# Whole-unit levels and shifted steps in an attention stage, and a first expert summed without its weight

## The chip, the cores and the metric

One core of one Trainium2 chip. The metric is the device time of one execution in microseconds; lower is better.

## The reference

Three stages, one after the other:

```python
for t in range(S):                       # linear attention with complex decay, B=4, H=8, S=768, D=48
    new_re = ar*S_re - ai*S_im           # a is first scaled to a magnitude of at most 0.999
    new_im = ar*S_im + ai*S_re
    S_re, S_im = new_re + k_t v_t^T, new_im
    y[t] = q_t^T S_re
h = x @ w_in                             # 3072 x 384 -> 2048, a rational function of h, then back to 384
x = (P(h) / (Q(h) + 1e-6)) @ w_out
P = exp(logits - logits.max())           # 8 experts; logits = x @ w_gate
for _ in range(8):                       # balance rows and columns
    P /= P.sum(1, keepdims=True) + 1e-9
    P /= P.sum(0, keepdims=True) + 1e-9
    P *= N / E
out = sum over e of P[:, e:e+1] * (relu(x @ w1[e]) @ w2[e])
```

All inputs and results are float32.

## The kernel before

**Attention** runs in eight units of four heads each. A unit has three streams, each written as a generator that every engine runs for itself (`natural`, `unit` and `tail`). `natural(u+1)` prepares the next unit: magnitudes (ScalarE squares, logarithms and exponentials, VectorE products), running products of the decays in groups, a scan over the segments, the products with q and k, and the transposes (TensorE L307, ScalarE copies them out, L616) of decay, q and k into a layout with time along the free dimension. `unit(u)` makes the 128x128 triangular attention blocks by levels: six small levels (sizes 0, 1, 2, 4, 8, 16, in 32x32 blocks, TensorE L355) and two large ones (32 and 64, L368). On each level TensorE multiplies the blocks, VectorE then scales q and k in place by the decay products of that size (`update`, a multiplication recorded at L425), and copies the level's entries under a mask (`copy_predicated`, L554). The next level's blocks need the scaled values. Each level is done in two halves of 96x1536. After the last level VectorE forms the totals of the next unit's decays. `tail(u-1)` finishes the unit before: k is turned back (`k_natural`, L381, copied by ScalarE), TensorE forms chunk states (L391), VectorE chains them (`state`), TensorE makes y from blocks and states in four parts (L406, L408), and ScalarE and VectorE split y into a rounded part and a rest (`y_high`, `y_low`).

The order on each engine is set by `woven`: after each step of `unit`, so many steps of `natural` and of `tail` follow, as two lists say, the same on all engines:

```python
WEAVE_NATURAL = (1, 1, 2, 2, 2, 3, 3, 3, 3, 3, 3, 3, 1)
WEAVE_TAIL = (2, 2, 1, 1, 1, 1, 1, 1, 1, 1, 1)
```

An engine runs its instructions in that order and waits by semaphores. PSUM is used in rings: three banks for the level blocks, two for transposes (a turn needs ScalarE's copy of the turn but one before), two for chunk states and y parts together (a y part needs VectorE's `y_low` of the part but one before). SP issues loads a unit or two ahead, each after `k_turned` of the next unit, and the stores of y after its last `y_low`.

**Feed forward** (L801 to L803 with L860 to L937) is not touched.

**Experts.** Each of 8 experts is done in two halves of 512 of its 1024 hidden columns, so there are 16 halves; a half runs over six tiles of 512 tokens. An "up" tile is four groups of nine matmuls (`three` with its three products of high and low parts, L801 to L803), from each of which ScalarE takes the positive part (L1114) and VectorE the rest (`hidden_low`, L1076). A "down" tile is four groups of twelve matmuls; VectorE multiplies each by the token's weight for the expert and adds it to `acc` (L1082). Down tile n follows up tile n+1. At the start of the stage TensorE makes the logits and turns them (L994); POOL clears `acc` and reduces the maximum over partitions (L1119 to L1123); ScalarE takes the exponentials (L1104); then VectorE balances the weights in eight steps, each of which needs a sum over partitions from TensorE (L1017). TensorE has one such sum behind each of its first eight up groups, and waits there for VectorE.

Of the kernel before, what the change touches and what calls it, by code (L numbers as in the profile page):

```python
# [14 lines left out]
P = 128  # L15
# [38 lines left out]
WEAVE_NATURAL = (1, 1, 2, 2, 2, 3, 3, 3, 3, 3, 3, 3, 1)  # L54
WEAVE_TAIL = (2, 2, 1, 1, 1, 1, 1, 1, 1, 1, 1)
# [31 lines left out]
def woven(main, natural, tail):  # L87

    for k, _ in enumerate(main):
        for steps, other in ((WEAVE_NATURAL, natural), (WEAVE_TAIL, tail)):  # L90
            for _ in range(steps[min(k, len(steps) - 1)]):
                next(other, None)
    for other in (natural, tail):
        for _ in other:
            pass


def build(nc, io, tables=None):
# [81 lines left out]
    with ExitStack() as st:  # L180
# [120 lines left out]
        def tensor_attention():  # L301
# [41 lines left out]
            def unit(u):  # L343
# [3 lines left out]
                for li, size, half in small_blocks():  # L347
                    if li:
                        pe.wait_ge(V.sem, V.at("scaled", u, half, li - 1))
                    wait_block_bank(u, nb)  # L350
                    out = block_bank(u, nb)
                    for n in range(HCH):
                        for j in range(CH // SUB):
                            s0 = (half * HCH + n) * CH + j * SUB
                            ins = pe.matmul(out[j * SUB:(j + 1) * SUB, n * SUB:(n + 1) * SUB],  # L355
                                            kt[:, s0:s0 + SUB], qt[:, s0:s0 + SUB], start=True, stop=True, tile_position=(0, j * SUB))
                    ins.then_inc(T.sem, T.tick("blocks", u, nb))
                    nb += 1
                    yield
                for size, half, runs in large_blocks():  # L360
                    pe.wait_ge(V.sem, V.at("scaled", u, half, 5 + (size == 64)))
# [9 lines left out]
                    yield  # L371

            def tail(u):
                kt, qt = KT[u % 2], QT[u % 2]
                pe.wait_ge(V.sem, V.at("scaled", u, 1, 7))
# [10 lines left out]
                for c in range(NCH - 1):  # L386
# [7 lines left out]
                    if c % 2:  # L394
                        yield
                pe.wait_ge(A.sem, A.at("diagonal_copied", u))
                for g, c0, n_c, i in Y_PARTS:
                    wait_sum_bank("y_low", u, i)
                    for c in range(c0, c0 + n_c):
# [10 lines left out]
                        if c % 2:  # L410
                            if c == c0 + n_c - 1:
                                ins.then_inc(T.sem, T.tick("y", u, i))
                            yield
# [4 lines left out]
            for u in range(NU):  # L418
                woven(unit(u), natural(u + 1) if u + 1 < NU else iter(()), tail(u - 1) if u else iter(()))
# [3 lines left out]
        def vector_attention():  # L423
# [94 lines left out]
            def update(u, half, size, li):  # L518

                lo, n = half * HN, HN // (2 * size)  # L520
                tl = tot[size][:, lo // size:(lo + HN) // size].rearrange("p (n u) -> p n u", u=2)[:, :, ::-1]
                kq = KQ[u % 2][:, lo:lo + HN]
                if size == 1:
                    kq = bass.AP(kq.tensor, kq.offset, [list(kq.ap[0]), [HU * S + 1, 2], [2, n]])
                    tt(kq, kq, tl.rearrange("p n u -> p u n"), ALU.mult, "scaled", u, half, li)
                else:
                    kq = bass.AP(kq.tensor, kq.offset, [list(kq.ap[0]), [2 * size, n], [HU * S + size, 2], [1, size]])
                    tt(kq, kq, tl.unsqueeze(3).broadcast_to([HD2, n, 2, size]), ALU.mult, "scaled", u, half, li)
# [9 lines left out]
            def unit(u):  # L538
                nb = 0
                ve.wait_ge(A.sem, A.at("component", u, N_G - 1))  # L540
                for li, size, half in small_blocks():
                    ve.wait_ge(T.sem, T.at("blocks", u, nb))
                    if size == 0:
                        q = QT[u % 2][:, halves[half]]
                        tt(q, q, MT[:, halves[half]], ALU.mult, "scaled", u, half, li)
                    else:
                        ve.wait_ge(V.sem, V.at("scaled", u, half, li - 1))
                        update(u, half, size, li)
                    c0 = half * HCH
                    if li:  # L550
                        ve.wait_ge(V.sem, V.at("blk", u, nb - 2))
                    elif u:
                        ve.wait_ge(A.sem, A.at("diagonal_copied", u - 1))
                    ve.copy_predicated(blk[:, c0:c0 + HCH, :], masks[:, li, :].unsqueeze(1).broadcast_to([P, HCH, SUB]),  # L554
                                       block_bank(u, nb)[:, 0:HCH * SUB].rearrange("p (n t) -> p n t", t=SUB)).then_inc(V.sem, V.tick("blk", u, nb))
                    nb += 1
                    yield
                for size, half, runs in large_blocks():
                    li = 6 + (size == 64)
                    ve.wait_ge(T.sem, T.at("blocks", u, runs[-1][0]))  # L560
                    ve.wait_ge(V.sem, V.at("scaled", u, half, li - 1))
                    update(u, half, size, li)
                    yield
# [5 lines left out]
            def tail(u):  # L569
                yield  # L570
                for c in range(NCH - 1):
# [12 lines left out]
                    if c % 2:  # L584
                        yield
                for g, c0, n_c, i in Y_PARTS:
                    for _ in range(n_c // 2):
                        yield
# [17 lines left out]
            for u in range(NU):  # L606
                woven(unit(u), natural(u + 1) if u + 1 < NU else iter(()), tail(u - 1) if u else iter(()))
# [3 lines left out]
        def scalar_attention():  # L611
# [9 lines left out]
            def natural(u):  # L621
# [26 lines left out]
                if u:  # L648
                    ac.wait_ge(V.sem, V.at("scaled", u - 1, 1, 1))
# [18 lines left out]
            def unit(u):  # L668
                for _ in small_blocks():
                    yield  # L670
                for size, half, runs in large_blocks():
# [7 lines left out]
                    yield  # L679
# [5 lines left out]
            def tail(u):  # L685
# [4 lines left out]
                for c in range(NCH - 1):  # L690
                    if c % 2:
# [3 lines left out]
                for g, c0, n_c, i in Y_PARTS:  # L695
                    for _ in range(n_c // 2):
                        yield
# [7 lines left out]
            for u in range(NU):  # L705
                woven(unit(u), natural(u + 1) if u + 1 < NU else iter(()), tail(u - 1) if u else iter(()))
# [256 lines left out]
    with ExitStack() as st:  # L963
# [22 lines left out]

        def tensor_experts():
# [9 lines left out]
            balanced = 0  # L997
            for u in range(HALVES):
# [3 lines left out]
                for what, n in up_tiles():  # L1002
                    hb = n % 2
                    if what == "up":
                        for f in range(NFH):
# [9 lines left out]
                            if balanced < SINKHORN:  # L1015
                                pe.wait_ge(V.sem, V.at("column_sums", balanced))
                                pe.matmul(bank[7][:, 256:256 + E], ones[:, :], colv[:, :], start=True, stop=True).then_inc(  # L1017
                                    T.sem, T.tick("column_sums", balanced))
                                balanced += 1
                    else:  # L1020
                        pe.wait_ge(V.sem, V.at("hidden_low", u, n, NFH - 1))
                        for t in range(PT):
                            ts = slice(t * P, (t + 1) * P)
                            if u or n:
                                pe.wait_ge(V.sem, V.at("added", *divmod(tile_of(u, n) - 1, NTT), t))
                            elif t == 3:
                                pe.wait_ge(V.sem, V.at("balanced"))
                            for f in range(NFH):
                                ins = three(bank[4 + t][:, 0:D], Hh[hb][:, f, ts], Hl[hb][:, f, ts], W2h[i][:, f, :], W2l[i][:, f, :],
                                            f == 0, f == NFH - 1)  # L1030
                            ins.then_inc(T.sem, T.tick("down", u, n, t))

        def vector_experts():
# [11 lines left out]
            def balance():  # L1045
                lg = bank[7][:, 0:NT * E]
                ve.wait_ge(T.sem, T.at("logits_turned"))
                ve.reduce_max(small[:, 7:8], lg, AX_X).then_inc(V.sem, V.tick("row_max"))
                ve.wait_ge(A.sem, A.at("exponential"))
                ve.wait_ge(G.sem, G.at("acc_cleared"))  # L1050
# [16 lines left out]
            next(balancing)  # L1067
            for u in range(HALVES):
                e = u // 2
                for what, n in up_tiles():  # L1070
                    hb = n % 2
                    if what == "up":
                        for f in range(NFH):
                            next(balancing, None)
                            ve.wait_ge(A.sem, A.at("hidden_high", u, n, f))
                            ve.scalar_tensor_tensor(out=Hl[hb][:, f, :], in0=bank[f][:, :], scalar=0.0, in1=Hh[hb][:, f, :].bitcast(F32),  # L1076
                                                    op0=ALU.max, op1=ALU.subtract).then_inc(V.sem, V.tick("hidden_low", u, n, f))
                    else:
                        for t in range(PT):
                            row = acc[:, n * PT + t, :]  # L1080
                            ve.wait_ge(T.sem, T.at("down", u, n, t))
                            ve.scalar_tensor_tensor(out=row, in0=bank[4 + t][:, 0:D], scalar=Pw[:, n * PT + t, e:e + 1], in1=row,  # L1082
                                                    op0=ALU.mult, op1=ALU.add).then_inc(V.sem, V.tick("added", u, n, t))
# [3 lines left out]
        def scalar_experts():  # L1087
# [8 lines left out]
            for n in range(NTT):  # L1096
# [4 lines left out]
            ac.wait_ge(G.sem, G.at("max"))  # L1101
            ac.mul(small[:, 9:10], small[:, 8:9], -1.0).then_inc(A.sem, A.tick())
            ac.wait_ge(A.sem, A.n)
            ac.activation(Pw[:, :, :].rearrange("p n e -> p (n e)"), bank[7][:, 0:NT * E], ACT.Exp, bias=small[:, 9:10]).then_inc(  # L1104
                A.sem, A.tick("exponential"))
            for u in range(HALVES):
                for what, n in up_tiles():
                    hb = n % 2
                    if what == "up":
                        for f in range(NFH):  # L1110
# [3 lines left out]
                            ac.activation(Hh[hb][:, f, :], bank[f][:, :], ACT.Relu).then_inc(A.sem, A.tick("hidden_high", u, n, f))  # L1114
                    elif n == 1 and u + 1 < HALVES:
# [32 lines left out]
        gpsimd_experts()  # L1148
# [30 lines left out]
```

## Time and profile before

| | us |
|---|---|
| median of 3 runs (2940.82 to 2942.50) | 2941.44 |
| the profiled execution | 2940.09 |
| its span in the profile | 2938.8 |
| attention, from the first level of unit 0 to the last y_low (about) | 800 |
| one inner attention unit | 105.86 |
| the last unit, first level's scaling to last level's | 52.73 |
| experts, first up group to first down group | 37.96 |

Busy shares over the whole span are means over stages with different limits, so the stages are read one by one: a window of one attention unit, of the last unit and of the start of the experts. In each the question is which engine is busy throughout, and for what the others wait.

### The profile page before, as it was taken

To read this page: it belongs to the slowest core of one execution; us is meant where nothing else is said; L and a number is where in the kernel's file an instruction comes from. 1 tells how busy PE (TensorE), PEld (TensorE's weight loads), DVE (VectorE), ACT (ScalarE), POOL (GpSimd) and SP (SyncE) were. 2 spreads that over 40 slices of the span, in tenths; PEclk is the share of its full clock that TensorE was granted. 3 is DMA by queue.
4 is the path that set the end of the run, shared out by engine and by line. 5 is a ranking of instruction groups with operands and counts; after the bars stand their busy time and mean duration, and the time that the engine had idled before them with its cause. 6 is when DMAs were issued, how large, how long until landed. Compare 5 with 4: busy or idle time off the path is not lost.

```text
span 2938.8 us, 49949 instructions
## 1 busy us (share of the span) xinstructions
PE 2448.5 (83%) x22046; PEld 2160.4 (74%) x22046; DVE 1618.7 (55%) x2473; ACT 900.9 (31%) x1421; POOL 258.0 (9%) x199
## 2 busy tenths in 40 slices
PE   1365355455477999998999999999999999999999
PEld 1254344344375888866998999899999999999998
DVE  7877877878757988865333333333333333333333
ACT  3143133224227988871112111211111111111111
POOL 0000000000004666550000000000000000000000
PEclk8566666666668999999999999999999999999999
DMA  2001101201115000001000000000000000000001
GB/s 73 4 34 58 44 16 58 79 2 58 37 51 174 1 1 1 1 22 43 1 22 22 2 21 22 22 1 22 22 22 1 22 22 22 1 22 22 1 11 54
DMA packets 62279, 82.02 MB, mean 28 GB/s; under 512 B 27504, under 2 KB 44144, under 8 KB 62064
## 3 DMA queue, kind: packets, MB, share of 16 engines
q1 hardware_dynamic: 62064, 78.83, 8.3%
q8 instruction: 174, 2.85, 0.4%
q14 instruction: 41, 0.34, 0.0%
HBM read 64.67 MB, written 14.16 MB: 27 GB/s over the span
## 4 chain that ended last, share of the span: by engine, by line
PE 68%; DVE 2%; ACT 1%; issue 1%; DMA 1%; POOL 0%; SPq 0%; ACTq 0%; DVEq 0%; POOLq 0%
PE bank L801 22%; PE bank L803 22%; PE bank L802 22%; PE bank L355 1%; DVE KQ L425 0%; PE bank L391 0%; PE bank L368 0%; PE bank L406 0%; DMA Wg<-in_moe_w_gate 0%; POOL gl L937 0%; DVE W L425 0%; ACT AT L616 0%; PE bank L307 0%; PE bank L408 0%; DMA entry<-in_moe_w_out 0%
## 5 line engine op out<-in xcount | busy, mean ns | idle before, releaser
L1114 ACT ACTIVATE Hh<-bank 128x512 fp32r<-128x512 f32 x384 | 229.7, 598 | 1314.9 <-PE bank L803 1314.9
L1076 DVE SCALAR_TENSOR_TENSOR Hl<-bank,Hh 128x512 fp32r<-128x512 f32 x384 | 265.6, 692 | 520.5 <-ACT Hh L1114 520.2
L1082 DVE SCALAR_TENSOR_TENSOR acc<-bank,Pw,acc 128x384 f32<-128x384 f32 x384 | 237.2, 618 | 506.6 <-PE bank L803 506.6
L803 PE MATMUL bank<-W2h,Hl 128*128 128x384 f32 x1536 | 514.1, 335 | 0.0
L801 PE MATMUL bank<-W2h,Hh 128*128 128x384 f32 x1536 | 514.0, 335 | 0.0
L802 PE MATMUL bank<-W2l,Hh 128*128 128x384 f32 x1536 | 513.6, 334 | 0.0
L803 PE MATMUL bank<-x_rest,W1l 128*128 128x512 f32 x960 | 374.8, 390 | 0.0
L802 PE MATMUL bank<-x_rest,W1h 128*128 128x512 f32 x960 | 374.6, 390 | 0.0
L801 PE MATMUL bank<-x_rest,W1h 128*128 128x512 f32 x960 | 373.9, 389 | 0.0
L801 PEld LDWEIGHTS bank<-W2h,Hh 128*128 128x128 f32 x1536 | 288.3, 188 | 3.1
L802 PEld LDWEIGHTS bank<-W2l,Hh 128*128 128x128 f32 x1536 | 288.3, 188 | 3.1
L803 PEld LDWEIGHTS bank<-W2h,Hl 128*128 128x128 f32 x1536 | 288.2, 188 | 0.0
L425 DVE TENSOR_TENSOR KQ<-KQ,TOT 96x1536 f32<-96x1536 f32 x96 | 168.0, 1750 | 87.6 <-PE bank L355 30.8
L931 POOL TENSOR_TENSOR uq<-uq,ab 128x512 f32<-128x512 f32 x96 | 124.4, 1296 | 998.4 <-DVE p L860 899.1
L803 PEld LDWEIGHTS bank<-x_rest,W1l 128*128 128x128 f32 x960 | 180.1, 188 | 37.7
L802 PEld LDWEIGHTS bank<-x_rest,W1h 128*128 128x128 f32 x960 | 180.2, 188 | 36.3
L801 PEld LDWEIGHTS bank<-x_rest,W1h 128*128 128x128 f32 x960 | 180.3, 188 | 36.0
L355 PEld LDWEIGHTS bank<-KQ 96*32 96x32 f32 x9216 | 115.9, 137 | 66.9 <-issue 50.6
L355 PE MATMUL bank<-KQ 96*32 96x32 f32 x9216 | 127.9, 224 | 43.9 <-issue 34.9
L307 PE MATMUL bank<-ident,QK 128*96 128x128 f32 x384 | 64.0, 317 | 119.6 <-DVE QK L425 110.9
L307 PEld LDWEIGHTS bank<-ident,QK 128*96 128x96 f32 x384 | 46.0, 143 | 131.3 <-DVE QK L425 111.9
L937 POOL TENSOR_TENSOR gl<-p,gh 128x512 fp32r<-128x512 f32 x96 | 125.1, 1304 | 51.9 <-ACT gh L923 51.9
(160 smaller groups left out, 3610.1 us busy)
## 6 DMA issues: line engine op xcount, KB each, us to landing
entry<-in_moe_w SPq DMA_DIRECT2D x32, 768.0 KB, 5.5
x_rest<-x_store SPq DMA_DIRECT2D x10, 768.0 KB, 8.0
entry<-in_a_re SPq DMA_DIRECT2D x8, 576.0 KB, 3.9
entry<-in_a_im SPq DMA_DIRECT2D x8, 576.0 KB, 5.0
entry<-in_q SPq DMA_DIRECT2D x8, 576.0 KB, 6.6
K<-in_k SPq DMA_DIRECT2D x8, 576.0 KB, 7.7
Vs<-in_v SPq DMA_DIRECT2D x8, 576.0 KB, 6.2
x_store<-yh SPq DMA_DIRECT2D x16, 288.0 KB, 3.4
```

Of the source, the lines that this page charges most:

```text
L307: ins = pe.matmul(out[0:HD2, t * P:(t + 1) * P], SOURCE[name][:, 4 * i + t, :, :].rearrange("p c d -> p (c d)"), ident[:, :], is_transpose ...
L355: ins = pe.matmul(out[j * SUB:(j + 1) * SUB, n * SUB:(n + 1) * SUB], kt[:, s0:s0 + SUB], qt[:, s0:s0 + SUB], start=True, stop=True, tile_p ...
L425: ve.tensor_tensor(out, a, b, op).then_inc(V.sem, V.tick(*name))
L801: pe.matmul(out, ah, bh, start=first, stop=False)
L802: pe.matmul(out, ah, bl, start=False, stop=False)
L803: return pe.matmul(out, al, bh, start=False, stop=last)
L931: po.tensor_tensor(uq_b[:, f % 2, :], uq_b[:, f % 2, :], ab_b[:, f % 2, :], ALU.mult).then_inc(G.sem, G.tick("q", f))
L937: po.tensor_tensor(gl_b[:, f % 2, :], p_b[:, f % RING, :], gh_b[:, f % 2, :].bitcast(F32), ALU.subtract).then_inc(G.sem, G.tick("g_low", f))
L1076: ve.scalar_tensor_tensor(out=Hl[hb][:, f, :], in0=bank[f][:, :], scalar=0.0, in1=Hh[hb][:, f, :].bitcast(F32), op0=ALU.max, op1=ALU.subtr ...
L1082: ve.scalar_tensor_tensor(out=row, in0=bank[4 + t][:, 0:D], scalar=Pw[:, n * PT + t, e:e + 1], in1=row, op0=ALU.mult, op1=ALU.add).then_in ...
L1114: ac.activation(Hh[hb][:, f, :], bank[f][:, :], ACT.Relu).then_inc(A.sem, A.tick("hidden_high", u, n, f))
```

## The change

In attention each level is done for the whole unit: one scaling of 96x3072 (`update` loses its `half`), with the two predicated copies behind it, and the same blocks on TensorE as before, now with a single wait for the scaled values. `unit` therefore has half as many steps, and the lists are new. They differ by engine: on TensorE the steps of `natural` come one level later, on VectorE those of `tail`. The tail's steps are cut anew (one for each y part, and one for the last chunk state), and of `tail` and `natural` the tail now comes first.

In the experts the first expert (halves 0 and 1) is summed into `acc` without its weight: half 0 is copied, half 1 added, and in half 2 the sum is multiplied by the first expert's weights before that half is added. The balancing may therefore end later: the column sums are made behind every second group (up or down) from the fifth on. The maximum goes through TensorE (a transpose and a product with ones) and VectorE; POOL has nothing left to do. In half 0 the down groups use three banks in turn.

```diff
-WEAVE_NATURAL = (1, 1, 2, 2, 2, 3, 3, 3, 3, 3, 3, 3, 1)
-WEAVE_TAIL = (2, 2, 1, 1, 1, 1, 1, 1, 1, 1, 1)
+WEAVE_NATURAL = (2, 4, 5, 6, 6, 6, 0, 2)
+WEAVE_TAIL = (2, 1, 1, 2, 2)
+LATER = (0,)
...
@@ TensorE, unit: small levels @@
-                        pe.wait_ge(V.sem, V.at("scaled", u, half, li - 1))
+                        pe.wait_ge(V.sem, V.at("scaled", u, li - 1))
...
-                    yield
+                    if half:
+                        yield
...
@@ TensorE, VectorE and ScalarE, tail: the steps @@
-                    if c % 2:
+                    if c % 2 or c == NCH - 2:
                         yield
...
@@ TensorE @@
-                woven(unit(u), natural(u + 1) if u + 1 < NU else iter(()), tail(u - 1) if u else iter(()))
+                woven(unit(u), (tail(u - 1) if u else iter(()), WEAVE_TAIL), (natural(u + 1) if u + 1 < NU else iter(()), LATER + WEAVE_NATURAL))
@@ VectorE @@
+                woven(unit(u), (tail(u - 1) if u else iter(()), LATER + WEAVE_TAIL), (natural(u + 1) if u + 1 < NU else iter(()), WEAVE_NATURAL))
@@ ScalarE @@
+                woven(unit(u), (tail(u - 1) if u else iter(()), WEAVE_TAIL), (natural(u + 1) if u + 1 < NU else iter(()), WEAVE_NATURAL))
...
@@ VectorE, unit @@
-                for li, size, half in small_blocks():
-                    ve.wait_ge(T.sem, T.at("blocks", u, nb))
+                for li, size in enumerate(LEVELS):
+                    ve.wait_ge(T.sem, T.at("blocks", u, nb + 1))
                     if size == 0:
-                        q = QT[u % 2][:, halves[half]]
-                        tt(q, q, MT[:, halves[half]], ALU.mult, "scaled", u, half, li)
+                        tt(QT[u % 2], QT[u % 2], MT[:, :], ALU.mult, "scaled", u, li)
                     else:
-                        ve.wait_ge(V.sem, V.at("scaled", u, half, li - 1))
-                        update(u, half, size, li)
+                        ve.wait_ge(V.sem, V.at("scaled", u, li - 1))
+                        update(u, size, li)
+                    for half in range(2):
...
                 for size, half, runs in large_blocks():
+                    if half:
...
+                        update(u, size, li)
+                        yield
...
@@ experts @@
+        def down_bank(u, n, t):
+            return bank[4 + ((n * PT + t) % 3 if u == 0 else t)]
+        FIRST_SUM, EVERY = 4, 2
+        def sum_after(g):
+            step, off = divmod(g - FIRST_SUM, EVERY)
+            return step if off == 0 and 0 <= step < SINKHORN else None
...
@@ TensorE, behind each group g @@
+            def between(g):
+                if g == 0:
+                    pe.wait_ge(V.sem, V.at("row_max"))
+                    pe.matmul(bank[6][0:1, 0:P], small[:, 7:8], ident[:, :], is_transpose=True, start=True, stop=True).then_inc(
+                        T.sem, T.tick("max_turned"))
+                if g == 1:
+                    pe.wait_ge(V.sem, V.at("max"))
+                    pe.matmul(bank[6][:, P:P + 1], ones[0:1, :], small[0:1, 8:9], start=True, stop=True).then_inc(T.sem, T.tick("max_spread"))
+                if sum_after(g) is not None:
+                    pe.wait_ge(V.sem, V.at("column_sums", sum_after(g)))
+                    pe.matmul(bank[7][:, 256:256 + E], ones[:, :], colv[:, :], start=True, stop=True).then_inc(
+                        T.sem, T.tick("column_sums", sum_after(g)))
...
@@ VectorE, behind each down group @@
+                            if u == 0:
+                                ve.tensor_copy(row, down_bank(u, n, t)[:, 0:D]).then_inc(V.sem, V.tick("added", u, n, t))
+                            elif u == 1:
+                                ve.tensor_tensor(row, down_bank(u, n, t)[:, 0:D], row, ALU.add).then_inc(V.sem, V.tick("added", u, n, t))
+                            else:
+                                if u == 2:
+                                    ve.tensor_scalar(row, row, Pw[:, n * PT + t, 0:1], None, ALU.mult).then_inc(V.sem, V.tick("weighted", n, t))
...
-        def gpsimd_experts():
-            po.memset(acc[:, n_lg:, :], 0.0).then_inc(G.sem, G.tick())
-            po.wait_ge(T.sem, T.at("logits_turned"))
-            po.memset(acc[:, 0:n_lg, :], 0.0).then_inc(G.sem, G.tick("acc_cleared"))
-            po.wait_ge(V.sem, V.at("row_max"))
-            po.partition_all_reduce(small[:, 8:9], small[:, 7:8], P, bass.bass_isa.ReduceOp.max).then_inc(G.sem, G.tick("max"))
```

## Rows read from the trace of the kernel before

**Rows 1.** The page, TensorE's granted clock in 40 slices, tenths of full speed.

```profile
PEclk8566666666668999999999999999999999999999
```

**Rows 2.** Windows: a unit, the last unit, experts' start and run; busy per engine, clock.

```profile
271.82:377.68 105.86, 53.58 (x1520) 45.92 (x1520) 83.63 (x133) 31.57 (x49) 0.00 (x0) 0.65 0.14 41
...
801.02:853.75 52.73, 42.09 (x1340) 37.77 (x1340) 38.47 (x41) 8.71 (x18) 0.00 (x0) 0.60 0.15 37
...
1322.40:1360.36 37.96, 24.03 (x88) 17.45 (x89) 23.93 (x76) 5.29 (x10) 2.55 (x2) 0.82 0.13 42
1360.36:1458.00 97.64, 97.64 (x498) 89.15 (x498) 35.21 (x54) 15.92 (x25) 0.00 (x0) 1.00 0.05 17
```

**Rows 3.** VectorE's waits in one inner unit: us in total, times, longest.

```profile
DVE KQ L425 <- PE bank L355: 7.7, 3, 4.0
DVE KQ L425 <- issue: 4.2, 1, 4.2
DVE KQ L425 <- PE bank L368: 3.8, 2, 2.1
DVE states L431 <- PE bank L391: 3.6, 1, 3.6
DVE states L425 <- PE bank L391: 1.2, 2, 0.6
```

**Rows 4.** Groups by form, attention, VectorE: busy us, mean ns, idle before.

```profile
L425 DVE TENSOR_TENSOR KQ<-KQ,TOT 96x1536 f32<-96x1536 f32 x96 | 168.0, 1750 | 87.6 <-PE bank L355 30.8 <-PE bank L368 28.6 <-issue 27.6
...
L554 DVE COPY_PREDICATED blk<-masks,bank 128x384 f32<-128x384 int32 x96 | 55.2, 575 | 0.0
...
L425 DVE TENSOR_TENSOR TOT<-TOT 96x768 f32<-96x768 f32 x8 | 7.6, 955 | 0.3
```

**Rows 5.** Timeline of TensorE, an inner unit, then the last: start, us, what, records.

```profile
274.04 2.37 PE L381 MATMUL bank<-ident,KQ 96*128 96x96 f32 x12 [4.15 <-ACT KN L616]
276.20 2.69 PE L391 MATMUL bank<-Vs,KN 128*96 128x48 f32 x16
278.82 1.51 PE L355 MATMUL bank<-KQ 96*32 96x32 f32 x96
...
309.23 1.03 PE L355 MATMUL bank<-KQ 96*32 96x32 f32 x96
...
359.89 2.85 PE L307 MATMUL bank<-ident,QK 128*96 128x128 f32 x12 [14.55 <-DVE QK L425]
...
846.58 5.38 PE L368 MATMUL bank<-KQ 96*64 96x64 f32 x48 [0.65 <-DVE KQ L425]
...
865.07 1.12 PE L406 MATMUL bank<-AT,Vs 128*48 128x128 f32 x8
...
868.94 0.43 PE L406 MATMUL bank<-AT,Vs 128*48 128x128 f32 x4
```

**Rows 6.** ScalarE: timeline at the end of a unit, and one group by form.

```profile
373.77 3.39 ACT L616 COPY AT<-blk 32x768 f32<-32x768 f32 x4
377.18 1.26 ACT L613 ACTIVATE W<-entry,small 128x1152 f32<-128x1152 f32 x1
...
L616 ACT COPY KQ<-bank 96x512 f32<-96x512 f32 x96 | 53.4, 583 | 98.0 <-PE bank L307 96.4
```

**Rows 7.** Window within an inner unit, columns as in rows 2.

```profile
274.00:290.50 16.50, 14.77 (x270) 13.73 (x272) 7.85 (x14) 5.29 (x7) 0.00 (x0) 0.50 0.01 2
```

**Rows 8.** Timeline of TensorE in the first unit, after 145 records of level 0.

```profile
77.19 1.93 PE L355 MATMUL bank<-KQ 96*32 96x32 f32 x128 [2.46 <-issue]
```

**Rows 9.** Timelines at the start of the experts: TensorE's sums, then one of ScalarE's results.

```profile
1334.80 0.59 PE L1017 MATMUL bank<-colv,ones 128*128 128x8 f32 x2 [8.72 <-DVE colv L1056]
...
1349.62 0.39 PE L1017 MATMUL bank<-colv,ones 128*128 128x8 f32 x2 [0.96 <-DVE colv L1056]
...
1353.12 0.39 PE L1017 MATMUL bank<-colv,ones 128*128 128x8 f32 x2 [0.95 <-DVE colv L1056]
...
1373.09 0.60 ACT L1114 ACTIVATE Hh<-bank 128x512 fp32r<-128x512 f32 x1 [1.44 <-PE bank L803]
```

More of the change, by code:

```diff
@@ L84, in at, with woven @@
         return self.table.get(name, self.step) if self.table else self.step
-def woven(main, natural, tail):
+def woven(main, *others):
     for k, _ in enumerate(main):
-        for steps, other in ((WEAVE_NATURAL, natural), (WEAVE_TAIL, tail)):
+        for other, steps in others:
             for _ in range(steps[min(k, len(steps) - 1)]):
                 next(other, None)
-    for other in (natural, tail):
+    for other, _ in others:
         for _ in other:
@@ L557, in unit @@
                     yield
                 for size, half, runs in large_blocks():
[L559 to L563, printed above, removed]
+                    if half:
+                        li = 6 + (size == 64)
+                        ve.wait_ge(T.sem, T.at("blocks", u, runs[-1][0]))
+                        ve.wait_ge(V.sem, V.at("scaled", u, li - 1))
+                        update(u, size, li)
+                        yield
@@ L583, in tail @@
                     settle()
-                    if c % 2:
+                    if c % 2 or c == NCH - 2:
                         yield
                 for g, c0, n_c, i in Y_PARTS:
-                    for _ in range(n_c // 2):
-                        yield
                     rows, cols, n = slice(0, 64 + HD), slice(c0 * CH, (c0 + n_c) * CH), n_c * CH
@@ L668, in unit @@
             def unit(u):
-                for _ in small_blocks():
+                for _ in LEVELS:
                     yield
@@ L1014, in tensor_experts @@
                             ins.then_inc(T.sem, T.tick("up", u, n, f))
[L1015 to L1019, printed above, removed]
+                            between(group)
+                            group += 1
                     else:
@@ L1048, in balance @@
                 ve.reduce_max(small[:, 7:8], lg, AX_X).then_inc(V.sem, V.tick("row_max"))
+                yield
+                ve.wait_ge(T.sem, T.at("max_turned"))
+                ve.reduce_max(small[0:1, 8:9], bank[6][0:1, 0:P], AX_X).then_inc(V.sem, V.tick("max"))
+                yield
                 ve.wait_ge(A.sem, A.at("exponential"))
-                ve.wait_ge(G.sem, G.at("acc_cleared"))
                 for step in range(SINKHORN):
@@ L1067, in vector_experts, with between @@
             next(balancing)
+            group = 0
+            def between(g):
+                if g == 0 or g == FIRST_SUM - 2 or sum_after(g) is not None:
+                    next(balancing, None)
             for u in range(HALVES):
@@ L1077, in vector_experts @@
                                                     op0=ALU.max, op1=ALU.subtract).then_inc(V.sem, V.tick("hidden_low", u, n, f))
+                            between(group)
+                            group += 1
                     else:
@@ L1100, in scalar_experts, with exponential @@
                     split(0)
[L1101 to L1105, printed above, removed]
+            def exponential():
+                ac.wait_ge(T.sem, T.at("max_spread"))
+                ac.mul(small[:, 9:10], bank[6][:, P:P + 1], -1.0).then_inc(A.sem, A.tick("minus_max"))
+                ac.wait_ge(A.sem, A.at("minus_max"))
+                ac.activation(Pw[:, :, :].rearrange("p n e -> p (n e)"), bank[7][:, 0:NT * E], ACT.Exp, bias=small[:, 9:10]).then_inc(
+                    A.sem, A.tick("exponential"))
             for u in range(HALVES):
@@ L1147, in build @@
         scalar_experts()
-        gpsimd_experts()
         sync_experts()
```

79 lines of the change are left out of this document (43 added, 36 removed).

## The prediction

> **What bounds the kernel now.** I read the page first. Its slices show TensorE's granted clock between 0.5 and 0.8 in the first thirteen of forty slices and at 0.9 or more later [rows 1]; its two levels are 0.50 (1.2 GHz, "low" below) and 1.00 (2.4 GHz, "high"). So there are two kinds of stage, and the table of windows gives each by itself [rows 2]. An inner attention unit takes 105.86 us, of which VectorE is busy 83.63 and TensorE 53.58 at a mean clock of 0.65: VectorE carries the unit, and what it waits for sets the rest. The expert stage is the reverse: TensorE is busy through the whole of a 97.64 us window, and only its first 37.96 us hold 14 us of TensorE idle. The view of VectorE's waits in one unit [rows 3] puts names to 20.5 us: TensorE's blocks (7.7, and 4.2 counted as issue), the 32 and 64 blocks (3.8), the chunk states (3.6 and 1.2).
>
> **One scaling for two.** The form table has 96x768 at 955 ns and 96x1536 at 1750 [rows 4]; the slope gives 3.35 us for 96x3072 against two of 1.75. Behind other work, where half of the fixed part is hidden, the eight merged scalings save a unit 0.6 us of VectorE. That is the whole direct gain. What it costs is order: while VectorE scaled one half, TensorE could make the other half's blocks. Now TensorE waits for the full scaling and VectorE for 192 block records, with only the woven steps between. So I follow the new order through an inner unit. A level on VectorE is 3.3 us plus two predicated copies of 0.575 that overlap a little: 4.3. TensorE's prices are from its timeline [rows 5]: 96 block records 1.51 us low and 1.03 high, a transpose 0.2 to 0.24 low, sixteen chunk-state matmuls 2.69, a y record 0.107 (36 records from 865.07 to 868.94), so 3.0 and 1.7 us for y parts of 28 and 16 records. Time 0 is the start of level 0's scaling.
>
> - Level 0 ends at 4.3. ScalarE now has the five k_natural copies ahead of the squares: twenty transposes (4.0), the last copy (0.5) and two squares of about 1.26 with their latency (2.3) [rows 5, 6] make 6.8, so the square sum waits 2.5.
> - Level 1's blocks stand behind the transposes and two chunk states: 4.0 + 2.7 + 3.0 = 9.7, a wait of 1.5 after the square sum. The near-one product and the step that needs ScalarE's correction (1.26) now follow each other: 1.4.
> - Levels 2 and 3 are covered. VectorE's 83.63, less sixteen scalings (28.0), twelve copies (6.9) and the totals (seven products, by the slope 4.3, with gaps 4.5), leave 44 us for 29 woven steps and the tail, up to 1.4 a step: five or six steps are longer than a chunk state and the blocks (4.4).
> - Level 4 starts 1.6 late: TensorE's second y part needs state 4, which VectorE now forms only after level 3's copies; behind it stand the part (1.7), sixteen decay transposes (3.8) and the blocks, high (2.1).
> - After level 4 VectorE forms y_low 0 and 1 and at once asks for the segment transposes. TensorE has first the third y part, held by its two-bank ring until y_low 0, then the fourth, eight decay transposes and the segments: 3.0 + 1.7 + 1.2 + 0.5, less 0.4 of VectorE's own work. Wait: 6.0.
> - Nothing is woven behind level 6's scaling (the 0 in the list), so VectorE waits for all of level 7's blocks; the last unit shows 5.38 us for these 48 records [rows 5]: 5.4.
> - The q and k transposes, which lay beside levels 6 and 7, stand behind level 7's blocks. Six q groups end after 4.9 (the first three 2.85 low, the rest faster) [rows 5], the last copy 0.6 later. On ScalarE the diagonal copies, 3.39 us, now come between the q and the k copies; six k copies of 0.58 with gaps take 4.2 [rows 6], level 0's blocks 2.1 to 3.0, say 2.5. Together 15.6 from the end of level 7's blocks. VectorE covers 3.3 (level 7) and 4.5 (totals): wait 7.8.
>
> The waits add to 2.5 + 1.5 + 1.4 + 1.6 + 6.0 + 5.4 + 7.8 = 26.2, against 20.5 now; less the 0.6 saved, an inner unit grows by 5.1, six of them by **31**. Bounds: with everything at the high clock the same waits are 1.3, 0, 1.4, 0, 3.6, 3.2 and 5.0, 14.5 in all, so -6.6 a unit; with every burst low and a fetch stop in two of them +9. I take the low clock for most because a stretch of 16.5 us with TensorE busy for 14.77 stayed at 0.50 [rows 7], and it was made of these very blocks, chunk states and y parts.
>
> **First and last unit.** Unit 0 needs both halves of level 0 first: TensorE issued 145 records and then stood 2.46 us in issue [rows 8], so level 0 starts 3.6 later; having no tail, the unit then grows by some 2.5 (level 7 and the q and k chain, less the old waits). **+6**. The Trainium skill (Runtime: NRT & Kernel Launch, Instruction fetch mechanics) says that the next page of instructions is fetched while the present one runs, so that crossing to it is mostly hidden. The row differs; by the page alone unit 0 would lose 2.5 less.
>
> In unit 7 only the tail is woven, and the levels become a chain. The steps from level to level: 9.7; 9.9 (4.3, states about 1.2, chunk state 1.4, blocks 3.0); 9.5; 9.8; 12.7 (y_low, two y parts, blocks); 6.3; 8.8; and the last scaling 3.3: 70 against 52.73 [rows 2]. **+17**, between +3 (high) and +22.
>
> SP issues the same loads in the same order; k_turned, on which they hang, falls before level 6 instead of beside it, and their first use is a unit later: nothing.
>
> **Experts.** The memsets and the reduction over partitions leave POOL; TensorE turns and spreads the maximum by two small matmuls, and the eight column sums move to every second group from the fifth on. Now TensorE stops 8.72 us before the first sum and about 0.95 before most others, 3.5 from sum to sum [rows 9]. Eight up groups with eight sums take 37.96 us [rows 2]. In the new order nothing waits: a group is 2.04 (0.60 + 1.44 between ScalarE's results) [rows 9], twice that low; the first two, partly low, 6.0; then 6 x 2.04, and 1.2 for two sums and two small matmuls: 19.4, a gain of 18.6. Six sums behind it cost 0.33 each, 2.0. VectorE's balancing step is 2.9 (the 3.5 less a hidden_low of 0.6), with two hidden_lows 4.3 in two groups of 4.4: it just fits. **-16.6**, between -12 (0.6 lost at each sum) and -19. The plain copy, the addition and the third half's extra multiplication run a tile ahead of their use on an engine busy 35 of 97.64 us: nothing.
>
> **Sum.** 31 + 6 + 17 - 16.6 = +37.4. The profiled execution took 2940.1 us (a span of 2938.8 and 1.3 around it), 1.3 below the median of 2941.4: 2977.5, and on the median's scale **2979 us**.
>
> **Rivals.**
> *The clock follows the longer bursts (faster).* Merged levels send 192 block records where 96 went; if the clock rises with that, the waits fall towards 14.5. It decides at some 20 us of waits per unit: below that the experts' gain wins. High throughout: -40 + 1 + 3 - 16.6 = -53, 2889; half way 2934. The blocks right behind sixteen transposes did go at 1.03 [rows 5]; the stretch at 0.50 speaks against it [rows 7]. The Trainium skill (TensorE: Matmul & The Clock Gate, Part 1: The HAM clock gate) has the low clock as the default, released by sustained activity, which speaks for this rival.
> *Only the experts count.* The shifted steps cover the merged waits about as well as the halves did, attention moves by +10 or so, and the sum lies at 2934 to 2950. Against it: level 7 and the q and k chain are order, not clock.
> *Instruction supply.* Long bursts meet a fetch stop as in unit 0 [rows 8], at two levels of each unit: +4 a unit and +5 in the last, 3000 to 3015.
>
> **Chances.** Forecast (2950 to 3000) 0.52, supply 0.14, experts only 0.14, faster 0.20. A measurement of this kernel can just tell 0.2%, 5.9 us, from no change. Of the experts-only case 0.08 lies within that and 0.06 above it. So faster 0.20, same 0.08, slower 0.72. The range for 8 in 10 runs from 2918, half of the fast case, to 3010, most of the slow one.
>
> **What would show it.** In the changed profile: an inner unit of some 111 us between level 0's scalings; VectorE idle 6 us ahead of the copy from the segment transposes, 5 ahead of level 7's scaling, 8 ahead of level 0's; 96x3072 at 3.35 us; a last unit near 70 us; in the experts no TensorE idle above 1 us after the first up group, and the first down some 19 us earlier. Units of 100 us at a clock well above 0.65 would prove the forecast wrong, as would k copies that end before VectorE's totals do.

## The result and the profile after

The changed kernel takes 2989.12 us (median of 4 runs, 2987.8 to 2990.85) against 2941.73 for the kernel before beside it: 1.0162 times as long, 95% interval 1.0144 to 1.0179, +47.4 us. The forecast was +37.4 and 2979. The profiled execution took 2990.85, with a span of 2989.5; that is 1.7 above its median, where the profiled one of before (2940.09) lies 1.6 below 2941.73, so the spans differ by 50.7.

The windows of the kernel after stand against [rows 2]: an inner unit, the last unit, the experts from the first up group to the first down group, and the stretch behind it.

```profile
core 0: us, PE busy (x) PEld busy (x) DVE busy (x) ACT busy (x) POOL busy (x), PEclk, DMA share, GB/s
401.39:514.13 112.74, 56.98 (x1522) 50.72 (x1522) 83.11 (x126) 31.40 (x48) 0.00 (x0) 0.61 0.13 39
851.38:922.60 71.22, 42.34 (x1252) 39.24 (x1251) 37.22 (x33) 10.85 (x21) 0.00 (x0) 0.52 0.12 27
1390.21:1409.63 19.42, 19.42 (x80) 15.22 (x80) 10.11 (x27) 4.66 (x9) 0.00 (x0) 0.91 0.24 82
```

The inner unit grew from 105.86 to 112.74 while VectorE's busy time fell by 0.52: all of it is waiting. TensorE was granted 0.61 in place of 0.65, in the last unit 0.52 in place of 0.60; the longer bursts did not raise the clock. The page's line of slices shows the same: thirteen slices lie below 0.9 as before, but seven of them at 0.5, where one was [rows 1]:

```profile
PEclk8556556656556999999999999999999999999999
```

From level 0's scaling in one unit to that in the next, the six inner units took 675.18 us against 635.11, +40.1. Unit 0 began its level 0 5.7 later and lasted 4.6 longer; the last unit took 18.5 more; what lies between it and the experts 1.0 less. The first up group came 67.8 later. From it to the first down group went 19.42 in place of 37.96, -18.5, and behind it 1.4 were lost: 67.8 - 18.5 + 1.4 = 50.7, the whole of the spans' difference.

VectorE's timeline of the inner unit from 401.39, its waits alone (start, us, instruction, count, the idle time before it and what ended it):

```profile
407.91 1.36 DVE L428 SCALAR_TENSOR_TENSOR W<-W 128x1152 f32<-128x1152 f32 x1 [2.20 <-ACT W L612]
410.30 3.35 DVE L425 TENSOR_TENSOR KQ<-KQ,MT 96x3072 f32<-96x3072 f32 x1 [1.03 <-PE bank L356]
...
418.33 1.36 DVE L425 TENSOR_TENSOR W<-W 128x1152 f32<-128x1152 f32 x1 [1.32 <-ACT W L612]
...
449.98 3.35 DVE L425 TENSOR_TENSOR KQ<-KQ,TOT 96x3072 f32<-96x3072 f32 x1 [2.97 <-issue]
...
460.90 0.41 DVE L431 COPY X<-bank 48x256 f32<-48x256 f32 x1 [5.71 <-PE bank L325]
...
497.08 3.35 DVE L425 TENSOR_TENSOR KQ<-KQ,TOT 96x3072 f32<-96x3072 f32 x1 [5.38 <-PE bank L370]
...
514.13 3.35 DVE L425 TENSOR_TENSOR KQ<-KQ,MT 96x3072 f32<-96x3072 f32 x1 [9.19 <-PE bank L356]
```

From the top: the square sum, level 1, the correction, level 4, the segment transposes, level 7, and level 0 of the next unit. They are the forecast's seven waits and there is no other: 27.8 us in all, against 20.5 before [rows 3]. The merged scaling takes 3.35 us against two of 1.75 [rows 4].

TensorE's timeline in the same unit shows what stands behind three of them:

```profile
446.08 1.78 PE L356 MATMUL bank<-KQ 96*32 96x32 f32 x174
449.51 0.35 PE L356 MATMUL bank<-KQ 96*32 96x32 f32 x18 [1.65 <-issue]
...
491.76 5.29 PE L370 MATMUL bank<-KQ 96*64 96x64 f32 x48 [17.81 <-DVE KQ L425]
496.98 1.08 PE L308 MATMUL bank<-ident,QK 128*96 128x128 f32 x8
...
505.29 3.70 PE L308 MATMUL bank<-ident,QK 128*96 128x128 f32 x16 [3.24 <-ACT KQ L615]
509.66 2.58 PE L356 MATMUL bank<-KQ 96*32 96x32 f32 x176 [0.67 <-ACT KQ L615]
513.53 0.44 PE L356 MATMUL bank<-KQ 96*32 96x32 f32 x16 [1.29 <-issue]
```

Level 4's blocks stop for 1.65 us with 18 records to go. Level 7's blocks run alone, after 17.81 us of idle and at the low clock. Only then come the q transposes and the first eight records of those for k, a gap of 3.24 in which ScalarE makes its 3.39 us of diagonal copies [rows 6], the other sixteen records for k, and level 0's blocks with a stop of 1.29.

### The profile page after: what moved, and what is told of

It is laid out like the page before. It is cut to its first block, busy times and chain, and to the rows that moved or that the text cites. A ratio compares the mean times of both kernels' runs of the same rounds, so it can differ in the third digit from the quotient of the medians.

```text
span 2989.5 us, 49835 instructions
## 1 busy us (share of the span) xinstructions
PE 2468.6 (83%) x22049; PEld 2190.9 (73%) x22049; DVE 1620.6 (54%) x2434; ACT 899.6 (30%) x1421; POOL 249.1 (8%) x196
## 4 chain that ended last, share of the span: by engine, by line
PE 76%; DVE 15%; issue 4%; ACT 3%; DMA 1%; SPq 0%; POOL 0%; DVEq 0%; ACTq 0%
PE bank L799 22%; PE bank L801 22%; PE bank L800 22%; DVE KQ L425 4%; DVE W L425 4%; PE bank L356 3%; PE bank L308 2%; PE bank L370 2%; PE bank L394 1%; DVE entry L425 1%; DVE blk L554 1%; PE bank L384 1%; DVE QK L425 1%; PE bank L409 1%; ACT KQ L615 1%
## 5 line engine op out<-in xcount | busy, mean ns | idle before, releaser
L1129 DVE SCALAR_TENSOR_TENSOR acc<-bank,Pw,acc 128x384 f32<-128x384 f32 x336 | 207.7, 618 | 412.9 <-PE bank L801 412.1
L425 DVE TENSOR_TENSOR KQ<-KQ,TOT 96x3072 f32<-96x3072 f32 x48 | 160.8, 3351 | 86.6 <-PE bank L370 43.8
L356 PE MATMUL bank<-KQ 96*32 96x32 f32 x9216 | 130.4, 229 | 72.4 <-issue 48.4
L370 PE MATMUL bank<-KQ 96*32 96x32 f32 (+1 forms) x1152 | 64.2, 265 | 150.0 <-DVE KQ L425 150.0
L370 PEld LDWEIGHTS bank<-KQ 96*32 96x32 f32 (+1 forms) x1152 | 62.0, 179 | 152.3 <-DVE KQ L425 152.3
```

Source lines behind the costliest of these rows:

```text
L425: ve.tensor_tensor(out, a, b, op).then_inc(V.sem, V.tick(*name))
L1129: ve.scalar_tensor_tensor(out=row, in0=down_bank(u, n, t)[:, 0:D], scalar=Pw[:, n * PT + t, e:e + 1], in1=row, op0=ALU.mult, op1=ALU.add). ...
```

## The experiments

The kernel before was timed beside each (2941.44, 2942.39 and 2941.14 us in the three groups). The mean inner unit is from level 0's scaling in unit 1 to that in unit 7, divided by six, in the one profile of each kernel.

| kernel | us | ratio to before, interval | mean inner unit |
|---|---|---|---|
| after | 2989.1 | 1.0162, 1.0144 to 1.0179 | 112.5 |
| experts only | 2923.5 | 0.9938, 0.9924 to 0.9953 | as before |
| attention only | 3006.3 | 1.0219, 1.0204 to 1.0234 | as after |
| segments first | 2949.2 | 1.0024, 1.0012 to 1.0036 | 106.2 |
| q and k beside levels | 2918.0 | 0.9919, 0.9904 to 0.9934 | 102.3 |
| diagonal last | 2964.3 | 1.0078, 1.0063 to 1.0093 | 109.1 |
| both moves | 2876.9 | 0.9777, 0.9762 to 0.9791 | 95.5 |
| warm | 2970.4 | 1.0098, 1.0081 to 1.0115 | 108.9 |
| two scalings | 2987.6 | 1.0154, 1.0139 to 1.0169 | 112.8 |
| own halves | 2953.6 | 1.0043, 1.0029 to 1.0057 | 109.1 |
| both moves, own halves | 2840.6 | 0.9660, 0.9645 to 0.9674 | 92.3 |

The theory: attention lost its time through order, in two ways, whole-unit levels that wait for each other and steps woven in at other places. Rivals: TensorE's clock alone; the wider instruction itself; instruction supply, that is, TensorE's stops in "issue" inside a burst, which no run was built to take away.

**The two halves of the change.** Each was built without the other.

```diff
 experts only:    attention of before, from tile_of on the code of after
 attention only:  attention of after, from tile_of on the code of before
```

> The attention of before with the experts of after. Theory: the two parts add up, and the experts give what the windows of after show, 37.96 - 19.42 = 18.5 us less before the first down group and 1.4 lost behind it: 2941.7 - 17 = 2924.5, between 2921 and 2928. Rival, that the gain of the experts is eaten by waits that this trace does not show (VectorE's two balancing steps on the way of the adds): 2935 to 2942.

> The attention of after with the experts of before. Theory: the attention alone costs what its first up group starts later, 67.8 us in the profiles, less a part that the profiled execution has beyond the median (1.7): 2941.7 + 65 = 3006, between 3001 and 3010. Rival, that the start of the experts hides a part of it: 2989 to 2998.

Measured were 2923.5 (-17.9) and 3006.3 (+64.9). The two add to +47.0, against +47.4 for the whole: to within 0.4 the parts don't touch each other. The forecast had -16.6 and +54.

**Where the steps stand.** Three moves in after, one list or one order each:

```diff
 segments first (TensorE)
-woven(unit(u), (tail(u - 1) ..., WEAVE_TAIL), (natural(u + 1) ..., LATER + WEAVE_NATURAL))
+woven(unit(u), (natural(u + 1) ..., LATER + WEAVE_NATURAL), (tail(u - 1) ..., WEAVE_TAIL))
 q and k beside levels (TensorE, then ScalarE)
-LATER + WEAVE_NATURAL      (0, 2, 4, 5, 6, 6, 6, 0, 2)
+                           (0, 2, 4, 5, 6, 6, 8, 2)
-WEAVE_NATURAL              (2, 4, 5, 6, 6, 6, 0, 2)
+                           (2, 4, 5, 6, 6, 6, 2, 2)
 diagonal last (ScalarE)
-WEAVE_NATURAL              (2, 4, 5, 6, 6, 6, 0, 2)
+                           (2, 4, 5, 6, 6, 6, 0, 4)
```

> After, with TensorE's order within a level turned round: natural's steps before tail's, so that the decay transposes and the segment transposes no longer stand behind the third and fourth y part. Theory of the order (waits come from where the woven steps stand): the 5.7 us before VectorE's copy from the segment transposes goes in six units, 2989 - 34 = 2955, 2950 to 2962. Theory of the merging (the loss comes from one scaling in place of two, whatever the order beside it): the wait only moves to the next level, 2983 to 2990.

> After, with the q transposes between levels 6 and 7 on TensorE and ScalarE, the k transposes right behind level 7, and the diagonal copies behind them. Theory of the order: the wait of 9 us before level 0 goes to 0 or 1 in seven units (k transposes 4, a copy 0.6 and blocks 2.5 to 3.0 against 7.8 of VectorE's own work), and level 7's wait of 5.4 to 3.3 to 5.4, by the clock: 2989 less 63 to 77, 2912 to 2926. Theory of the merging: the chain of scaling and blocks stays, and at most the 3.4 of the diagonal copies goes, 2963 to 2975.

> After, with ScalarE's four diagonal copies behind the k copies and nothing else moved. Theory of the order: the 3.39 us of the copies leave the path to level 0's blocks in seven units, and the k transposes follow the q transposes without a stop at the high clock, 3.4 to 4.3 a unit: 2989 less 24 to 30, 2959 to 2965. Rival, that level 0 is held by the transposes and blocks alone: 2983 to 2989.

> The two moves of segments_first and qk_beside_levels together. Theory of the order: they stand at different places of the unit and add up, 2989 - 40 - 71 = 2878, between 2872 and 2890. Rival, that one removed wait shows up as the other's (VectorE then waits at level 4 or 5 for blocks): 2895 to 2915.

Each move took away the wait it aimed at. Segments first: VectorE's timeline of a unit shows no wait ahead of the copy from the segment transposes (5.71 in after) and none at level 4 (2.97), which I had not expected to go; a new one stands at level 5, and 40 us are won. Diagonal last: level 0's wait falls from 9.19 to 4.55, and 25 us are won. The copy and level 5 in the first, then level 0 in the second:

```profile
441.85 0.41 DVE L431 COPY X<-bank 48x256 f32<-48x256 f32 x1
...
450.55 3.35 DVE L425 TENSOR_TENSOR KQ<-KQ,TOT 96x3072 f32<-96x3072 f32 x1 [1.74 <-PE bank L356]
```

```profile
498.34 3.35 DVE L425 TENSOR_TENSOR KQ<-KQ,MT 96x3072 f32<-96x3072 f32 x1 [4.55 <-PE bank L356]
```

Of the kernel with q and k beside the levels, TensorE's timeline at the end of a unit:

```profile
454.29 5.02 PE L308 MATMUL bank<-ident,QK 128*96 128x128 f32 x24 [12.02 <-DVE QK L425]
460.09 3.01 PE L370 MATMUL bank<-KQ 96*64 96x64 f32 x48 [0.78 <-DVE KQ L425]
...
467.47 1.72 PE L356 MATMUL bank<-KQ 96*32 96x32 f32 x176 [0.67 <-ACT KQ L615]
471.48 0.33 PE L356 MATMUL bank<-KQ 96*32 96x32 f32 x16 [2.30 <-issue]
```

and VectorE's waits for level 7 and level 0 there:

```profile
463.14 3.35 DVE L425 TENSOR_TENSOR KQ<-KQ,TOT 96x3072 f32<-96x3072 f32 x1 [3.10 <-PE bank L370]
471.98 3.35 DVE L425 TENSOR_TENSOR KQ<-KQ,MT 96x3072 f32<-96x3072 f32 x1 [0.98 <-PE bank L356]
```

The q transposes now run while VectorE scales level 6. Level 7's blocks follow them directly and take 3.01 us where they took 5.29, and level 0's wait is 0.98 in place of 9.19. The two moves together give 2876.9, 65 us below before, although every level is still merged.

**The clock.** Twelve multiplications of the identity, whose result nothing reads, stand ahead of level 7's blocks; the order is that of after.

```diff
+if (size, half) == (64, 0) and u + 1 < NU:
+    pe.wait_ge(V.sem, V.at("q_turned", u + 1))
+    for _ in range(12):
+        pe.matmul(bank[7][:, 384:512], ident[:, :], ident[:, :], start=True, stop=True)
```

> After, with twelve idle 128x128 products by the identity into an unused part of a bank, issued by TensorE from the moment q is ready until level 6 is scaled, where it otherwise idles 17.8 us; nothing reads them. Theory of the low clock: the 48 records of level 7 and the q transposes behind them go at 1.00 in place of 0.50, level 7's wait falls from 5.4 to 3.3 and the q chain by about 1, seven units: 2989 - 20 = 2969, between 2963 and 2977. Rival, that the blocks are held by their banks and ScalarE's copies and not by the clock: 2987 to 2992.

TensorE's timeline with these fills:

```profile
473.60 4.62 PE L367 MATMUL bank<-ident 128*128 128x128 f32 x24 [12.01 <-DVE QK L430]
479.40 3.01 PE L375 MATMUL bank<-KQ 96*64 96x64 f32 x48 [1.18 <-DVE KQ L430]
...
494.95 1.86 PE L357 MATMUL bank<-KQ 96*32 96x32 f32 x192 [0.67 <-ACT KQ L620]
```

The same 48 records take 3.01 us: the low clock there came from what TensorE did, or did not do, just before. The kernel wins 18.7 us. Level 7's wait is 3.10 in each of the seven units with fills, where it was 5.2 to 5.4; that makes 15.6. The rest is not the clock alone: with the fills, stops in issue fall at other places, and level 0's 192 records here run in 1.86 without one, where after had one of 1.29. The clock is a part of the loss and no rival to the order, since the wait for the q and k chain remains (6.65 at this unit's end, up to 9.46 at others).

**The merged scaling.** Two kernels put the halves back, in after's order of steps; a third, below, adds both moves to the second.

```diff
 two scalings: V signals each half, TensorE waits for its own
-tt(kq, kq, ..., ALU.mult, "scaled", u, li)
+for half in range(2): tt(kq, kq, ..., ALU.mult, "scaled", u, li, half)
-pe.wait_ge(V.sem, V.at("scaled", u, li - 1))
+pe.wait_ge(V.sem, V.at("scaled", u, li - 1, half))
 own halves: besides, each half on VectorE waits for its own blocks and is copied next
-ve.wait_ge(T.sem, T.at("blocks", u, nb + 1))
+for half in range(2):
+    ve.wait_ge(T.sem, T.at("blocks", u, nb))
```

> After, with each level's scaling as two of 96x1536 again, each with its own signal, so that TensorE may begin the first half's blocks 1.7 us earlier; the order of everything else is that of after. Theory of the order: only waits that hang on a scaling shrink: level 7's by 1.7 in eight units, and two or three more in the last unit; 0.6 a unit is paid for the second instruction. 2989 - 13 + 5 - 4 = 2977, between 2970 and 2986. Theory of the merging: the loss of the overlap is most of the 65 us of the attention, so 2955 or less.

> After's order of the streams, but every level in two halves as before: each 96x1536 scaling waits for its own half's blocks, is followed by its half's predicated copy, and gives its own signal. (The run with two scalings kept the wait for both halves' blocks ahead of the first scaling, so it gave TensorE an earlier signal but VectorE no earlier start.) Order theory: VectorE gains where a level's wait ended with its own blocks, 1.0 at level 1 and some 2.2 at level 4, nothing at levels 7 and 0, where TensorE's transposes behind the blocks set the next start; 3.2 us in each of six inner units, and some 1.35 at each of seven levels in the last unit: 2987.5 - 19 - 9 = 2958 us (2945 to 2972). Merging theory (the halves' pipeline between the two engines is most of what was lost): below 2940. If the halves are worth nothing: 2980 to 2990.

> Both moves of the streams (segments ahead of the tail on TensorE, q and k transposes beside the levels) and every level in two halves with waits of their own. Order theory: the square sum's wait stays (ScalarE), the waits of levels 1 and 4 (1.0 and 2.0 us in the run with both moves) go, 3 us a unit, and some 9 in the last unit: 2877 - 18 - 9 = 2850 us (2838 to 2865). If the halves are worth nothing beside the moved streams: 2872 to 2880.

Two scalings gave almost nothing: 2987.6, 10 us above what I expected. VectorE's waits for levels 4, 7 and 0 in a unit of it:

```profile
450.54 3.42 DVE L425 TENSOR_TENSOR KQ<-KQ,TOT 96x1536 f32<-96x1536 f32 x2 [3.85 <-issue]
...
496.08 3.42 DVE L425 TENSOR_TENSOR KQ<-KQ,TOT 96x1536 f32<-96x1536 f32 x2 [3.81 <-PE bank L370]
...
513.67 3.43 DVE L425 TENSOR_TENSOR KQ<-KQ,MT 96x1536 f32<-96x1536 f32 x2 [9.68 <-PE bank L356]
```

Level 7's wait is 1.57 shorter. Level 4's is 0.88 longer, since TensorE's stop ahead of its last 18 records lasted 2.33 in place of 1.65, and level 0's is 0.49 longer. An early signal to TensorE is worth little while VectorE still asks for all 192 records before it begins. Own halves takes that away, and wins 35.5 us. Its waits for the same levels, then levels 1 and 2 in the last unit:

```profile
436.95 1.75 DVE L425 TENSOR_TENSOR KQ<-KQ,TOT 96x1536 f32<-96x1536 f32 x1 [0.49 <-DVE PG L425]
439.96 1.75 DVE L425 TENSOR_TENSOR KQ<-KQ,TOT 96x1536 f32<-96x1536 f32 x1 [0.77 <-PE bank L356]
...
480.43 1.75 DVE L425 TENSOR_TENSOR KQ<-KQ,TOT 96x1536 f32<-96x1536 f32 x1 [1.24 <-PE bank L370]
482.99 1.76 DVE L425 TENSOR_TENSOR KQ<-KQ,TOT 96x1536 f32<-96x1536 f32 x1 [0.81 <-PE bank L370]
...
498.06 1.75 DVE L425 TENSOR_TENSOR KQ<-KQ,MT 96x1536 f32<-96x1536 f32 x1 [8.81 <-PE bank L356]
...
835.45 1.75 DVE L425 TENSOR_TENSOR KQ<-KQ,MT 96x1536 f32<-96x1536 f32 x1 [5.47 <-PE bank L356]
837.59 1.75 DVE L425 TENSOR_TENSOR KQ<-KQ,MT 96x1536 f32<-96x1536 f32 x1
844.54 1.76 DVE L425 TENSOR_TENSOR KQ<-KQ,TOT 96x1536 f32<-96x1536 f32 x1 [3.70 <-PE bank L356]
```

The first half is scaled and copied while TensorE makes the second half's blocks, so the second scaling at level 1 of the last unit waits for nothing; that unit takes 60.0 in place of 71.2. In the inner unit I had expected nothing at level 7, and its two waits add to 2.05 in place of 5.38. Inner units win 3.4 each, 20.6 in all, and unit 0 5.7 (3.0 at its start). At level 0 the gain does not stay: the square sum waits 4.36 in place of 2.20, for ScalarE's squares, which stand behind TensorE's transposes. On the moved streams the halves are worth 36.3 again (2876.9 to 2840.6): the two causes add.

What follows: of attention's +64.9, some 35 are the waits of whole-unit levels (after against own halves) and some 30 the other places of the steps (own halves against experts only, 2953.6 - 2923.5, which share the experts' code and both have halves). Which of the places make up the 30 was not tested one by one: with halves the two moves win 113.0 (2953.6 - 2840.6), so they do more than undo the shift. The instruction itself saves 4.5 us: all 64 scalings of whole levels are busy 214.5 us merged and 219.0 as pairs of halves in a row. The last kernel, with the experts' half of the change, both moves and halves of their own, takes 2840.6 and beats before by 100.6.

## Why the prediction was right

The direction, the mechanism and the size of most terms held, and 2989.1 lies in the range (2918 to 3010), though 10 us above the forecast. By its steps:

- **One scaling for two.** 3.35 us, as the slope gave [rows 4]. The saving forecast, 0.6 a unit, is 4.5 / 8 = 0.56. That the price would be order was right; own halves shows that the merging's share of it is some 35 us.
- **Inner units: +31 forecast, +40.1 measured.** This is the term that was mis-sized. Forecast and measured waits: square sum 2.5 and 2.2, level 1 1.5 and 1.0, correction 1.4 and 1.3, level 4 1.6 and 3.0, segments 6.0 and 5.7, level 7 5.4 and 5.4, level 0 7.8 and 9.2. The two that ran over hold TensorE's issue stops, 1.65 and 1.29, which I had priced only as the rival of instruction supply; the other five came out 1.2 shorter than forecast together, which hid part of it. At level 0 the chain behind level 7's blocks took 17.0 (496.98 to 513.97) against 15.6 worked out. Its last step, level 0's blocks, took 4.31 where I had 2.5, and 1.29 of that is the stop; the steps ahead of it were 0.4 shorter.
- **Unit 0: +6 forecast, +10.3 measured.** Level 0 began 5.7 later. Own halves, which waits for half the blocks, begins 3.0 earlier than after, so that much is the wait for both halves. Of the rest, 2.3 lie in a load at the very start, which landed at 7.26 and not 4.92. The two kernels with one part alone show 7.10 and 7.09, the one with the attention of before too, and no other profile lies below 7.01; there is but one profile of before to hold against them, and what makes it stays open. Held against the profile of experts only, which has the same attention as before, unit 0 begins 3.1 later and lasts 5.1 longer: 8.2, nearer to the forecast.
- **Last unit: 70 forecast, 71.2 measured.** The steps measured (8.9, 11.0, 11.0, 9.8, 12.1, 6.2, 8.8, 3.4) lie within 0.8 of the forecast's, but for the second and third, which it had 1.1 and 1.5 too short; that the total fits is in part luck, since the first and fifth were 0.8 and 0.6 too long. TensorE's timeline shows what the two lacked:

```profile
864.98 2.76 PE L394 MATMUL bank<-Vs,KN 128*96 128x48 f32 x16 [4.76 <-DVE states L431]
...
876.37 1.49 PE L394 MATMUL bank<-Vs,KN 128*96 128x48 f32 x8 [5.17 <-DVE states L425]
877.79 2.66 PE L356 MATMUL bank<-KQ 96*32 96x32 f32 x179
881.71 0.43 PE L356 MATMUL bank<-KQ 96*32 96x32 f32 x13 [1.26 <-issue]
```

  Ahead of level 2's blocks stand two chunk states (2.76), where I had one (1.4), and level 3's blocks stop for 1.26.
- **Experts: -16.6 forecast, -17.9 measured** by the kernel with that part alone. The way from first up to first down is 19.42 against 19.4 worked out, and TensorE is busy through all of it, so the balancing step fits into its two groups. Behind it 1.4 were lost, where I had six sums at 0.33, 2.0.

The rivals: the clock did not follow the longer bursts; it fell. The Trainium skill (TensorE: Matmul & The Clock Gate, Part 1: The HAM clock gate) has sustained activity release the clock. The fills show that direction, 5.29 to 3.01 us, but block matmuls and what stands ahead of them at the start of a unit did not do it here. In after TensorE was busy without a break for 9.42 us, with the last records of level 0, k's transposes, two chunk states and the 192 records of level 1, and was granted 0.50:

```profile
400.78:410.20 9.42, 9.42 (x245) 8.69 (x245) 5.67 (x4) 5.60 (x8) 0.00 (x0) 0.50 0.01 3
```

"Only the experts count" failed by attention's +64.9. Instruction supply came true in part: as its rival said, TensorE stopped at two levels on VectorE's path, for 2.9 together in the unit shown where the rival had 4. Before had stops in its bursts too (34.9 us in attention against 48.4), but in the unit of [rows 3] none stands ahead of a wait of VectorE. The wait of 4.2 that is counted there as issue is no such stop; TensorE's burst ahead of it ran through, as the two timelines of before show:

```profile
324.80 2.49 PE L355 MATMUL bank<-KQ 96*32 96x32 f32 x192
...
326.43 1.75 DVE L425 TENSOR_TENSOR KQ<-KQ,TOT 96x1536 f32<-96x1536 f32 x1 [4.21 <-issue]
```

So the two stops are more than the miss of the unit shown, which grew by 6.9 where the forecast had 5.1, and they may be up to 2.9 of the 6.9. No run takes them away, so what they cost by themselves stays open.

## What to carry to other kernels

Merging two instructions on one engine saves their fixed part, here 0.07 us a pair; the two halves were also a pipeline between two engines, and that was worth eight times as much (35.5 us net against 4.5). To learn whether halves matter, undo the waits on both sides: an early signal alone left the other engine asking for everything. And a step moved to a place with no cover shows up as the wait of whoever needs its last result: look for work of that step that can run beside the engine that is busy then.

## What the runs showed of the hardware

TensorE's stops "issue" inside bursts of small records go with the place in the program. In the unit of after that begins at 401.39, from the stop at its start (400.78 in TensorE's timeline) to those at 431.18, 449.51, 464.95 and 513.53, TensorE has 634, 253, 254 and 380 matmul records: each is within one of a multiple of 127. In the kernel with fills, which has 24 more records in a unit, the bursts of the units meet stops at other places, and level 0's 192 records at 494.95 meet none. That fits the prediction's rival of instruction supply, but no run shows why TensorE stops there.

Where a stop falls into such a burst, a faster clock can be lost on it. In after the last sixteen records of level 0 start 3.87 us after the burst began (509.66 to 513.53, 2.58 of work and 1.29 of stop). With the q and k transposes beside the levels the same 176 records took 1.72, the stop 2.30, and the last sixteen came after 4.01 us.

The same records ran at either level of the clock, by what TensorE did just ahead of them. The windows of level 7's 48 records, first in after, then with the q and k transposes beside the levels (columns as in the first fence):

```profile
491.76:497.00 5.24, 5.24 (x49) 5.17 (x49) 0.00 (x0) 1.42 (x3) 0.00 (x0) 0.52 0.75 298
```

```profile
460.09:463.10 3.01, 3.01 (x49) 2.94 (x50) 0.00 (x0) 1.42 (x3) 0.00 (x0) 1.00 0.88 326
```

Behind 17.81 us of idle they ran at 0.52, nearly all of it the lower of the two levels (1.2 GHz); behind 24 records of 128 columns, q transposes here and unread products in the kernel with fills, at 1.00 (2.4 GHz) and in 3.01 us in both.
